# Output products of a first MLP over 384 columns in two banks by turns, with the biases and weight splits of the stage before rearranged

**Profiler page.** One profiled execution on the slowest core, in us unless ns is written; L12 is line 12 of the kernel. 1 busy time (PEld: TensorE's weight loads), 2 busy tenths in 40 slices (PEclk: granted clock), 3 DMA queues, 4 the chain that ended last, 5 costly groups with the idle time before them and its releaser, 6 DMA issues.

```text
span 491.6 us, 8561 instructions
## 1 busy us (share of the span) xinstructions
PE 483.9 (98%) x3320; PEld 412.7 (84%) x3320; DVE 259.6 (53%) x690; ACT 142.8 (29%) x363; POOL 181.8 (37%) x256
## 2 busy tenths in 40 slices
PE   8999999999999999999999999999999999999997
PEld 7778877889999999989888888888888888888885
DVE  7989976676757575761543443344334333433340
ACT  4878873424323232331111111121111112111112
POOL 4689996999991303034999100000000000000000
PEclk9999999999999999999999999999999999999999
DMA  6887651330000000461000000020000002000002
GB/s 193 258 226 223 174 186 45 141 117 2 1 0 1 1 1 1 147 227 55 0 1 0 2 0 0 1 85 1 0 1 0 0 2 86 1 0 2 0 0 87
DMA packets 17212, 27.92 MB, mean 57 GB/s; under 512 B 1489, under 2 KB 8209, under 8 KB 17169
## 3 DMA queue, kind: packets, MB, share of 16 engines
q1 hardware_dynamic: 16352, 26.95, 17.2%
q10 hardware_dynamic: 816, 0.39, 0.3%
HBM read 24.20 MB, written 3.15 MB: 56 GB/s over the span
## 4 chain that ended last, share of the span: by engine, by line
PE 85%; DVE 5%; POOL 5%; ACT 3%; issue 2%; DVEq 0%; ACTq 0%; POOLq 0%
PE bank L680 27%; PE bank L662 26%; PE bank L560 12%; PE bank L587 12%; POOL pr L414 3%; PE bank L519 2%; ACT pr L709 2%; PE bank L502 2%; PE bank L572 2%; PE bank L485 1%; PE bank L600 1%; POOL wil L375 1%; DVE sb L1005 1%; DVE den L1013 1%; DVE stats L1073 1%
## 5 line engine op out<-in xcount | busy, mean ns | idle before, releaser
L1153 DVE TENSOR_SCALAR gw<-bank,acol 128x512 f32<-128x512 f32 x48 | 36.0, 750 | 158.5 <-PE bank L662 158.5
L861 ACT ACTIVATE gh<-gw 128x512 fp32r<-128x512 f32 x48 | 30.4, 633 | 216.3 <-DVE gw L1155 216.3
L662 PE MATMUL bank<-xh,w1h 128*128 128x512 f32 x192 | 74.9, 390 | 0.0
L662 PE MATMUL bank<-xh,w1l 128*128 128x512 f32 x192 | 74.7, 389 | 0.0
L662 PE MATMUL bank<-xl,w1h 128*128 128x512 f32 x192 | 74.7, 389 | 0.0
L680 PE MATMUL bank<-w2h,gh 128*128 128x512 f32 x192 | 74.7, 389 | 0.0
L680 PE MATMUL bank<-w2l,gh 128*128 128x512 f32 x192 | 74.7, 389 | 0.0
L680 PE MATMUL bank<-w2h,gl 128*128 128x512 f32 x192 | 74.7, 389 | 0.0
L587 PE MATMUL bank<-lnh,woh 128*128 128x256 f32 x192 | 54.4, 283 | 0.2 <-issue 0.2
L587 PE MATMUL bank<-lnh,wol 128*128 128x256 f32 x192 | 54.3, 283 | 0.0
L587 PE MATMUL bank<-lnl,woh 128*128 128x256 f32 x192 | 54.3, 283 | 0.0
(11 more groups left out here) (99 smaller groups left out, 816.3 us busy)
## 6 DMA issues: line engine op xcount, KB each, us to landing
w_raw<-in_moe_w_in SPq DMA_DIRECT2D x4, 1024.0 KB, 7.6
w_raw<-in_moe_w_out SPq DMA_DIRECT2D x4, 1024.0 KB, 9.5
vw<-in_v SPq DMA_DIRECT2D x8, 384.0 KB
out<-ostg SPq DMA_DIRECT2D x12, 256.0 KB, 2.1
qT<-in_q SPq DMA_DIRECT2D x7, 384.0 KB, 4.1
kT<-in_k SPq DMA_DIRECT2D x7, 384.0 KB, 5.0
wi_raw<-in_moe_w_in SPq DMA_DIRECT2D x4, 512.0 KB, 4.5
wo_raw<-in_moe_w_out SPq DMA_DIRECT2D x4, 512.0 KB, 4.6
```

The costliest lines, as they stand in the source:

```text
L662: last = nc.tensor.matmul(gps[n % 4], w[:, q, kk, P * c:P * (c + 1)], x, start=(kk == 0 and w is w1h and x is hi), stop=(kk == KD - 1 and ...
L861: nc.scalar.activation(gh[n % GRING][:, :], gw[:, n % 2, :], ACT.Copy).then_inc(gh_ready, 1)
L1153: nc.vector.tensor_scalar(dst, src, 0.0, acol[:, f:f + 1], ALU.min, ALU.mult).then_inc(gneg_done, 1)
```

**Old kernel.**

| what | value |
|---|---|
| median of 3 runs | 493.89 us |
| the profiled execution, its own time | 493.41 us |
| the profiled execution, span of its records | 491.6 us |
| TensorE matmul busy | 483.9 us (98%) |
| VectorE / ScalarE / GpSimd busy | 259.6 / 142.8 / 181.8 us |
| granted TensorE clock, mean | 1.0 |

**Computes.**

```python
scores = scale * q @ k.T - slope[h] * dist          # causal window of 96 keys, and 8 global keys
x = softmax(masked scores) @ v                       # -> 1536 x 512
h = x @ w_in                                         # 512 -> 1024, "up"
solu = h * softmax(h)
ln = (solu - mean) / sqrt(var + 1e-6) * g_ln
x2 = ln @ w_out                                      # 1024 -> 512, "down"
y = leaky(x2 @ w1, alpha) @ w2                       # 512 -> 2048 -> 512
```

**Patch.**

- The down products go in 4 groups of 384 tokens instead of 6 of 256. The four output blocks of a group (128 of the 512 outputs each) are computed one after the other in two PSUM banks by turns, and ScalarE empties each block by itself; before, the four blocks of a group lay in two banks, half a bank each.
- The order of tiles on every engine is rewritten for groups of three: four buffers for SoLU tiles instead of two, and one more tile of up product ahead.
- The attention's biases: one table (distance, with what is masked folded in) is scaled into the bias of each head, by ScalarE for heads 0 to 3, GpSimd for 4 and 5, VectorE for 6 and 7; before, VectorE made all, one pair of heads in each early step.
- GpSimd splits w_in in 16 pieces of 256 columns, one in each of the steps 3 to 18, instead of 8 pieces of 512 columns in chosen steps from 5 to 17. The first x is split in four pieces of its own.
- The second MLP's projection trails its hidden product by 4 blocks instead of 3; w1's quarters 2 and 3 are loaded and split later.

```diff
 def down(g):
-    pe.wait_ge(lnl_ready, 4 * g + 4)
-    for n in range(2):
+    for m in range(KD):
+        wait(pe, x2_evac, KD * g + m - 1)
         for kk in range(K1):
...
-            for m in (n, n + 2):
-                if n == 0 and kk == 0:
-                    wait(pe, x2_evac, 2 * g + m // 2 - 1)
-                for w, y in ((woh, lnh), (woh, lnl), (wol, lnh)):
-                    last = nc.tensor.matmul(x2ps[m // 2][:, GT * n:GT * (n + 1)],
-                                            w[:, kk, P * m:P * (m + 1)], y[:, kk, :],
+            if m == 0 and kk % 4 == 0:
+                pe.wait_ge(lnl_ready, 2 * WIDE * (g + 1) - 1 + kk // 4)
...
+            for w, y in ((woh, lnh), (woh, lnl), (wol, lnh)):
+                last = nc.tensor.matmul(x2ps[m % 2][:, 0:WT], w[:, kk, P * m:P * (m + 1)], y[:, kk, :],
...
+        last.then_inc(x2_done, 1)

 # TensorE
-ln_transposes(0, 0)
-up(1, 0)
-up(1, 1, parts=range(0, 2))
-ln_transposes(0, 1)
-up(1, 1, parts=range(2, 4))
+up(2)
...
+ln_transposes(0)
+up(3)
+ln_transposes(1)
+up(4)
+up(5)
+ln_transposes(2)
+up(6)
 pe.wait_ge(x_ready, STEPS)
 down(0)
-for g in range(1, GROUPS - 1):
-    for t in range(2):
-        ln_transposes(g, t)
-        up(g + 1, t)
-    down(g)
+for n in range(WIDE, BTILES - WIDE):
+    ln_transposes(n)
+    if n + 4 < BTILES:
+        up(n + 4)
+    if n % WIDE == WIDE - 1 and n // WIDE < WIDES - 2:
+        down(n // WIDE)
...
 hidden(0)
-ln_transposes(GROUPS - 1, 1)
+down(WIDES - 2)
+ln_transposes(BTILES - 3)
 hidden(1)
-down(GROUPS - 1)
...
 hidden(2)
+ln_transposes(BTILES - 1)
+hidden(3)
+down(WIDES - 1)

 # ScalarE, each group after the first
+n = WIDE * g
+b_ln(n)
+if n + 3 < BTILES:
+    b_exp(n + 3)
+b_x2(g - 1, 0)
+b_ln(n + 1)
+b_x2(g - 1, 1)
+b_x2(g - 1, 2)
+b_ln(n + 2)
+b_x2(g - 1, 3)
+b_lnh(n)
+b_lnh(n + 1)
+if n + 4 < BTILES:
+    b_exp(n + 4)
+b_lnh(n + 2)
+if n + 5 < BTILES:
+    b_exp(n + 5)

 # VectorE, each group after the first
+if n + 3 < BTILES:
+    b_max(n + 3)
+b_norm(n)
+if n + 3 < BTILES:
+    b_solu(n + 3)
+b_norm(n + 1)
+b_norm(n + 2)
+b_lnl(n)
+if n + 4 < BTILES:
+    b_max(n + 4)
+b_lnl(n + 1)
+if n + 4 < BTILES:
+    b_solu(n + 4)
+    b_max(n + 5)
+b_lnl(n + 2)
+if n + 5 < BTILES:
+    b_solu(n + 5)

 # GpSimd, attention steps
-IN_AT = {5: 0, 7: 1, 9: 2, 11: 3, 13: 4, 14: 5, 16: 6, 17: 7}
-X_AT = {19: 0, 20: 1}
+IN_FROM, X_FROM = 3, 18
 for m in range(STEPS):
     normalise(m)
-    if m in IN_AT:
-        split_in(IN_AT[m])
-    if m in X_AT:
+    if IN_FROM <= m < IN_FROM + IN_PIECES:
+        split_in(m - IN_FROM)
+    if X_FROM <= m < X_FROM + KD:
         pool.wait_ge(x_ready, STEPS // B)
-        split_x(0, X_AT[m])
+        split_x0(m - X_FROM)

 # biases
-    last = nc.vector.scalar_tensor_tensor(bias[:, h, :], dist, -slope, mask, ALU.mult, ALU.add)
+    last = nc.scalar.activation(bias[:, h, :], dist, ACT.Copy, scale=-slope(h))                              # heads 0 to 3
+    last = nc.gpsimd.tensor_scalar(bias[:, h, :], dist, -slope(h), 1.0, ALU.mult, ALU.mult)                  # heads 4, 5
+    last = nc.vector.tensor_scalar(bias[:, h, :], dist, -slope(h), None, ALU.mult)                           # heads 6, 7
```

More of the change, by code:

```diff
@@ L57, in attention_then_two_mlps @@
     GT = 256
+    WIDE = 3
+    WT = WIDE * P
     TOK = B * S
     GROUPS = TOK // GT
+    BTILES = TOK // P
+    WIDES = TOK // WT
     KD = DM // P
@@ L69, in attention_then_two_mlps @@
     BLOCKS = CGROUPS * K2
-    LAG_D = 3
+    LAG_D = 4
     GRING = 4
@@ L73, in attention_then_two_mlps @@
     QF = F2 // QUARTERS
-    SPL = 512
+    SPL_IN = 256
+    IN_PIECES = KD * F1 // SPL_IN
     PARTS = 4
@@ L175, in attention_then_two_mlps @@
         g_key_i = at("g_key_i", XH + 12 * S, [P, S], i32)
[L177 to L181, removed]
+        lnh = at("lnh", WK, [P, K1, WT], f32r)
+        lnl = at("lnl", M2 + 16384, [P, K1, WT], f32r)
+        eb = [at("eb0", M2 + 28672, [P, F1]), at("eb1", WK + 12288, [P, F1])]
+        solu_at = at("solu", M2 + 49152, [P, 4, F1])
+        solu = [solu_at[:, (n + 2) % 4, :] for n in range(4)]
         gh, gl = ([at(f"g{part}{n}", WK + off + 2048 * k, [P, CT], f32r)
@@ L223, in attention_then_two_mlps @@
         zeros_ready, pt_zeros_ready = sem("zeros_ready"), sem("pt_zeros_ready")
-        tab_step, bias_made, sums_set = sem("tab_step"), sem("bias_made"), sem("sums_set")
+        tab_step, sums_set = sem("tab_step"), sem("sums_set")
+        tab_ready, bias_act, bias_pool, bias_dve = sem("tab_ready"), sem("bias_act"), sem("bias_pool"), sem("bias_dve")
         glob_ready = sem("glob_ready")
@@ L250, in regions, with slope @@
             return kT[:, u % DEEP, REG:].rearrange("p (r c) -> p r c", c=REG)
+        def slope(h):
+            return 2.0 ** (-8.0 * (h + 1) / H) / SCALE
+        dist = tab[:, 2, :]
         def window(n, j):
@@ L314, in _ @@
             sp.wait_ge(x_ready, STEPS)
-            for n in range(QUARTERS - 1):
+            for n in range(QUARTERS // 2):
                 load_w1(n)
-            sp.wait_ge(h_done, 2 * GROUPS)
+            sp.wait_ge(h_done, BTILES)
             for n in range(PARTS):
                 load_weights(w2_raw, w2, w2_in, n)
-            sp.wait_ge(tr_done, 4 * GROUPS)
-            load_w1(QUARTERS - 1)
+            sp.wait_ge(tr_done, 2 * BTILES)
+            for n in range(QUARTERS // 2, QUARTERS):
+                load_w1(n)
             for g in range(CGROUPS):
@@ L361, in _ @@
                            channel_multiplier=0).then_inc(iota_done, 1)
-            pool.wait_ge(bias_made, 1)
+            pool.wait_ge(tab_ready, 1)
+            for h in (4, 5):
+                last = nc.gpsimd.tensor_scalar(bias[:, h, :], dist, -slope(h), 1.0, ALU.mult, ALU.mult)
+            last.then_inc(bias_pool, 1)
             nc.gpsimd.iota(g_key_i[:, :], pattern=[[1, S]], base=0, channel_multiplier=0).then_inc(g_iota_done, 1)
@@ L377, in split_in @@
             def split_in(n):
-                kk, cols = n // 2, slice(SPL * (n % 2), SPL * (n % 2 + 1))
+                kk, cols = divmod(n, F1 // SPL_IN)
+                cols = slice(SPL_IN * cols, SPL_IN * (cols + 1))
                 pool.wait_ge(wi_in[kk], 16)
@@ L401, in split_w2, with split_x0 @@
                 split(w2h[:, f, :], w2l[:, f, :], w2_raw[:, f, :], w2_ready)
+            def split_x0(kk):
+                split(xh[:, 0, kk, 0:GT], xl[:, kk, 0:GT], xT[:, kk, 0:GT], xs0_ready)
             def split_x(g, m):
@@ L416, in normalise, with split_x2 @@
                 last.then_inc(pn_ready, 1)
-            IN_AT = {5: 0, 7: 1, 9: 2, 11: 3, 13: 4, 14: 5, 16: 6, 17: 7}
-            X_AT = {19: 0, 20: 1}
+            IN_FROM, X_FROM = 3, 18
             for m in range(STEPS):
                 normalise(m)
-                if m in IN_AT:
-                    split_in(IN_AT[m])
-                if m in X_AT:
+                if IN_FROM <= m < IN_FROM + IN_PIECES:
+                    split_in(m - IN_FROM)
+                if X_FROM <= m < X_FROM + KD:
                     pool.wait_ge(x_ready, STEPS // B)
-                    split_x(0, X_AT[m])
-            for m in range(2):
-                split_x(1, m)
+                    split_x0(m - X_FROM)
+            for g in range(1, GROUPS // B):
+                for m in range(2):
+                    split_x(g, m)
             for n in range(K1):
                 split_out(n)
[L433 to L442, removed]
+            pool.wait_ge(x_ready, STEPS)
+            for g in range(GROUPS // B, GROUPS):
                 for m in range(2):
                     split_x(g, m)
+            for n in range(QUARTERS // 2):
+                split_w1(n)
+            def split_x2(g):
+                pool.wait_ge(x2_evac, KD * -(-GT * (g + 1) // WT))
+                for m in range(2):
+                    split_x(g, m)
+            EARLY = GT * GROUPS - WT
+            for g in range(EARLY // GT):
+                split_x2(g)
             for f in range(K1):
@@ L449, in _ @@
                 else:
-                    pool.wait_ge(x2_done, 2 * GROUPS)
+                    pool.wait_ge(x2_done, KD * WIDES)
                 split_w2(f)
[L452 to L455, removed]
+                if f == 3:
+                    pool.wait_ge(x2_done, KD * WIDES)
+                    split_w1(2)
             for f in range(K1, K2):
@@ L458, in _ @@
                 if f == K1 + 1:
-                    split_w1(QUARTERS - 1)
+                    split_w1(3)
+            for g in range(EARLY // GT, GROUPS):
+                split_x2(g)
         @block.tensor
@@ L547, in general_pair, with up @@
                         pe.wait_ge(g_x_ready, s + 1)
-            def up(g, t, parts=range(KD)):
+            def up(n, parts=range(KD)):
+                g, t = divmod(n, 2)
                 if parts[0] == 0:
-                    if t == 0:
-                        pe.wait_ge(xs_ready, 2 * (g + 1))
-                    wait(pe, solu_done, 2 * g + t - 1)
+                    if n == 0:
```

(225 more changed lines are left out.)

14 lines of the change are left out of this document (5 added, 9 removed).

**Predicted.** TensorE was taken to bound the kernel from 71 us to the end. The sum was 493.9 - 2.4 + 6 - 0.5 = 497.0 us, range 491.5 to 499.5, with chance 0.65 of slower.

**After the run.** New time over old: 1.0228, so slower.

The changed kernel takes 504.97 us (median, 504.42 to 505.86) against 493.88 us: ratio 1.0228, 95% interval 1.0213 to 1.0243. It is 11.1 us slower; 3.1 us were forecast, and the time lies above the range.

What follows compares the result with a forecast made beforehand.

Steps and rivals of the forecast that it cites:

- The gain of wider products: Output products of the first MLP: 384 products of 384 columns at 0.1735 us replace 576 of 256, 2.4 us less.
- The wait for the second bank: Fourth output block, first two of four groups: TensorE waits 3 us each for ScalarE to empty the bank, 6 us lost.
- The front: Stretch before the first up products: finer splits start earlier but cost more pieces, VectorE loses biases; no change, 1 us either way.
- The strongest way to be faster: Norms run far enough ahead that no bank is waited for, finer splits bring the front forward 2 us: 489.5 us.

**Why the direction was right and the size wrong.**

The main cause of the 11.1 us is two losses of nearly equal size, each undone by itself. One is in the front, the attention up to the first up product: GpSimd's finer splits of w_in hold up a small VectorE operation in sixteen attention steps, and the first x, split in four pieces instead of two, is complete one step later. With both splits as before the change the kernel took 497.78 us, 7.2 us less (in its profiled execution 1.6 us of the gain came of TensorE's clock, which did not fall behind one wait elsewhere). The other is a PSUM bank that ScalarE empties too late for the fourth output block of a group: with one line of ScalarE's order moved it took 497.08 us, 7.9 us less. With both mended it took 490.31 us, 3.6 us under the kernel before.

- **The gain of wider products (forecast 2.4 us): right.** A product over 384 columns takes 16.67/96 = 0.1736 us, as estimated halfway between 256 and 512 columns; four groups take 66.7 us instead of 69.1. The sum also took off 0.5 us without saying for what; the kernel before waits once 0.5 us for the transposes, and the changed kernel does not.

- **The wait for the second bank (forecast 6 us in two groups): right in mechanism and place, short in size.** The two waits are 2.6 us each, 5.2 us. The reckoning along VectorE and ScalarE up to the emptying (15.5 us, against 12.5 of TensorE) was sound: from the start of the maximum to the end of the emptying it measured 15.1 us, with 1.2 us for the exponential instead of 1.3 and 0.38 for the emptying instead of 0.5. Left out of the sum was that the products behind such a wait can take longer: the 24 products there took 6.0 us instead of 4.17, most of it by TensorE's granted clock, which fell to the lower of its levels behind the wait. Together that is 8.9 us in the trace, and 7.9 us came back in the median when the emptying was moved ahead of the next tile's layer norm.

- **The front (forecast no change, 1 us either way): this step failed, and it took the time out of the range.** The prediction counted GpSimd's work: two steps earlier, pauses filled, ten more fixed costs. (It read GpSimd at nine tenths for most of 15 to 75 us; the row has six and eight tenths up to 37 us.) The sum of the work was indeed harmless: with a small VectorE addition left out and all the fine pieces kept, a step took 2.76 us, against 2.78 in the kernel before. What the count could not see is an order in time. In each of sixteen steps GpSimd runs normalisation (1.5 us), cast and subtraction (0.72 us), and the subtraction is under way when VectorE, 0.1 us later, comes to add 1e-9 to the softmax's sums (`den`, 128 x 5 numbers). That addition lasts until the subtraction ends, 0.64 us instead of 0.17; the reciprocal hangs on it, and GpSimd's next normalisation on the reciprocal, so GpSimd waits 0.35 us. Its next subtraction then starts at the same distance, the meeting repeats, and the step is 2.70 us of GpSimd's work and 0.35 of wait: 3.05 us.

  The Trainium skill, page "SBUF — State Buffer", section "Who interferes with whom", says that a VectorE tensor_scalar may run in a mode with two ports, that one pair of ports is shared with GpSimd as an exclusive lock for a whole instruction, and that the later comer waits. The trace agrees: `den` ends 0.03 us behind the subtraction it started in.

  The second miss in the front is the first x. In pieces of one a step, four pieces end a step later than two did, which costs 1.70 us. The sixteen longer steps cost 4.25 us, the steps ahead of them are 0.80 us shorter, and the first half tile of up products lost 1.4 us to the lower clock: the front ended 6.56 us late.

  The kernel before showed the meeting in its trace: one `den` took 1.20 us and one 0.65 us, where the median of 24 is 0.17 us. The view of lines gives means and hid it; the view of that tile gives minimum, median and maximum.

- **Biases off VectorE: no part in the loss.** With only the splits put back, biases still on three engines, the front is where it was before the change (71.12 against 71.03 us). The steps ahead of the splits are even 0.80 us shorter in the changed kernel; that this comes of the biases is likely, but no run put them back alone.

- **The strongest way to be faster (489.5 us: no bank waited for, and the front 2 us earlier): neither condition held in the changed kernel.** With both losses mended the kernel took 490.31 us, with no bank waited for and the first up product at 70.98 us, not 2 us earlier. That this is near 489.5 us is in part luck: by the terms of the prediction's own sum, which takes off 0.5 us more, its two conditions give 489.0 us, and without an earlier front 491.0 us.

- **The range (up to 499.5 us)** gave the front 1 us either way, though VectorE and GpSimd wait for each other in every attention step. A small delay that returns in each step adds up: 3.05 against 2.78 us in sixteen steps is over 4 us. With the front mended the time, 497.78 us, lies in the range.

**What to carry to other kernels.**

Where a short VectorE operation stands in a ring of dependences with GpSimd, look at its durations one by one before GpSimd's work is cut finer or spread over all steps: work that is spread evenly can meet the same operation every time, where work in lumps met it now and then. With two banks by turns, write down for each bank which instruction of the emptying engine stands ahead of the emptying, and what that instruction waits for; an emptying belongs ahead of anything that hangs on a longer chain. Where work is cut into one piece a step, count in which step the piece ends that another engine waits for. Price a wait of TensorE at more than its length, since the products behind it may run at the lower clock.

**What the runs showed of the hardware that was not expected.**

- A VectorE addition of a constant to 128 x 5 numbers takes 0.17 us alone and 0.64 us when it meets a GpSimd subtraction over 128 x 256; met with one over 128 x 512 it took up to 1.25 us. The reciprocal over the same numbers took 0.18 to 0.19 us in every step of the run without the addition, also where it ran inside such a subtraction. Why the one is held up and the other not, no run here shows.
- Idle time of 2.5 to 2.6 us on TensorE brought the granted clock down in some cases and not in others. The first twelve up products took 4.41 us in the changed kernel and 2.98 us with the emptying moved, behind the same wait of 2.5 us; with the coarse pieces the block behind one wait of 2.6 us took 4.45 us and behind the other 6.02 us. What decides it stays open. At the lower level products over 384 columns follow each other at 0.32 us. The Trainium skill, page "TensorE: Matmul & The Clock Gate", section "What's actually happening", gives two levels, 1.2 and 2.4 GHz. If each column takes one clock, 384 columns at 1.2 GHz make 0.32 us by estimate, and the trace agrees.
- From 256 over 384 to 512 columns the time of a product lies on a straight line: 0.120, 0.1736 and 0.227 us. Drawn on to no columns, the line leaves some 0.013 us of each (2 x 0.120 - 0.227), an estimate.
